# Turns of the identity between the tensor engine's first operations

**Profiler page.** How to read it: one execution, slowest core, us unless ns; L and a number is a source line. 1 busy time by engine, 2 the same in 40 slices (tenths; PEclk the granted TensorE clock), 3 DMA queues, 4 the chain that set the end, 5 groups by cost and what they waited for, 6 DMA issues and landing times.

```text
span 549.6 us, 10376 instructions
## 1 busy us (share of the span) xinstructions
PE 524.5 (95%) x3459; PEld 429.5 (78%) x3460; DVE 374.5 (68%) x682; ACT 279.6 (51%) x492; POOL 148.8 (27%) x138
## 2 busy tenths in 40 slices
PE   3999999999999999999999998999999999999994
PEld 1877667676777776658897787999999999999993
DVE  6886978788979797889986502574656555555552
ACT  3776767676767676676435211453433333333330
POOL 1387390918182733104001530000000001000000
PEclk9999999999999999999999999999999999999998
DMA  8624625252534116005914238337371455464741
GB/s 309 229 45 173 191 70 189 71 180 82 170 90 159 44 44 197 17 15 189 319 52 151 102 135 276 104 118 262 138 238 39 179 191 202 161 227 148 249 145 34
DMA packets 40584, 81.56 MB, mean 148 GB/s; under 512 B 5257, under 2 KB 13155, under 8 KB 40548
## 3 DMA queue, kind: packets, MB, share of 16 engines
q1 hardware_dynamic: 29296, 67.07, 36.6%
q10 hardware_dynamic: 9012, 7.74, 4.5%
q0 software_dynamic: 2240, 6.31, 3.0%
HBM read 66.47 MB, written 12.92 MB: 144 GB/s over the span
## 4 chain that ended last, share of the span: by engine, by line
PE 83%; DVE 6%; DMA 5%; ACT 2%; issue 2%; ACTq 0%; POOL 0%; SPq 0%; POOLq 0%; DVEq 0%
PE sq L1121 21%; PE misc L909 10%; PE pv L927 9%; PE pv L1134 5%; PE pv L1133 5%; PE pv L1138 5%; PE sq L898 3%; PE sq L899 2%; PE st L899 2%; PE st L898 2%; DVE prob L1232 1%; PE misc L1111 1%; DMA kk<-in_kkT 1%; DVE is_best L1211 1%; DMA shares<-by_query 1%
## 5 line engine op out<-in xcount | busy, mean ns | idle before, releaser
L1121 PEld LDWEIGHTS sq<-rowsT,w_sb 128*128 128x128 f32 x1024 | 116.7, 192 | 2.7 <-DVE rowsT L1444 1.5
L1121 PE MATMUL sq<-rowsT,w_sb 128*128 128x128 f32 x1024 | 117.0, 275 | 1.3 <-DVE rowsT L1444 1.3
L667 ACT ACTIVATE prob<-prob,row_min 128x768 f32<-128x768 f32 x96 | 89.4, 932 | 18.9 <-DVE prob L1232 18.5
L909 PEld LDWEIGHTS misc<-ident,prob 128*128 128x128 f32 x576 | 65.0, 141 | 34.2 <-issue 19.4
L909 PE MATMUL misc<-ident,prob 128*128 128x128 f32 x576 | 82.7, 277 | 6.1 <-DVE probT L1239 3.5
L1359 DVE TENSOR_TENSOR w_lo<-w_in,w_hi 128x1024 fp32r<-128x1024 f32 x64 | 74.4, 1220 | 6.0 <-ACT w_hi L791 5.6
L823 ACT ACTIVATE hidden_hi<-sq 128x512 fp32r<-128x512 f32 x32 | 19.2, 599 | 114.0 <-PE sq L1121 114.0
L1239 DVE COPY probT<-misc 128x384 f32<-128x384 f32 x96 | 53.3, 555 | 32.8 <-PE misc L909 32.7
L791 ACT ACTIVATE w_hi<-w_in 128x1024 fp32r<-128x1024 f32 x64 | 62.8, 1048 | 20.5 <-DMA w_in<-in_w 9.9
L927 PE MATMUL pv<-probT,v_tok 128*64 128x384 f32 x384 | 72.3, 498 | 0.7 <-ACT probT L659 0.7
L612 POOL DMA_INDIRECT out<-rows_out,tags x16 | 15.8, 985 | 203.1 <-DVE rows_out L1470 203.1
(11 more groups left out here) (216 smaller groups left out, 853.9 us busy)
## 6 DMA issues: line engine op xcount, KB each, us to landing
w_in<-in_w SPq DMA_DIRECT2D x32, 512.0 KB, 4.4
w_sb<-in_w SPq DMA_DIRECT2D x32, 512.0 KB, 3.4
qk<-in_qkT SPq DMA_DIRECT2D x8, 768.0 KB, 6.1
qq<-in_qqT SPq DMA_DIRECT2D x8, 768.0 KB, 4.3
kk<-in_kkT SPq DMA_DIRECT2D x8, 768.0 KB, 6.1
scattered<-blank SPq DMA_DIRECT2D x21, 257.0 KB, 6.3
rows_in<-scattered ACTq DMA_DIRECT2D x18, 257.0 KB, 4.0
v_tok<-in_v SPq DMA_DIRECT2D x16, 192.0 KB, 2.6
```

Source lines behind the costliest of these rows:

```text
L667: act.activation(p[:, :], p[:, :], ACT.Exp, scale=-1.0, bias=row_min[:, u % KEPT_MIN:u % KEPT_MIN + 1], accum_out=sums[k % 2][:, 2 * (j % ...
L909: mm = pe.transpose(misc[:, g, cols(j)], prob[u % KEPT][:, cols(3 * g + j)], ident[:, :])
L1121: mm = pe.matmul(banks[f // 4][:, (f % 4) * P:(f % 4 + 1) * P], w1_sb[r][:, c, f * P:(f + 1) * P], rowsT[:, c, :], start=(c == 0), stop=(c ...
```

**Starting point.**

- median of 3 runs: 553.11 us (552.29 to 554.84)
- profiled execution: 551.36 us, of which the span 549.6 us
- granted TensorE clock, whole span: 0.997
- PE busy (matmuls): 524.5 us, 95%
- PEld busy (weight loads): 429.5 us, 78%
- DVE busy: 374.5 us, 68%
- ACT busy: 279.6 us, 51%
- POOL busy: 148.8 us, 27%
- PE share of the chain that ended last: 83%

**Task.**

```python
def _attn_ref(q, k, v, centroids):            # 2 x 8 heads, 768 tokens, head_dim 64, 16 clusters
    q_n, k_n, c_n = (each divided by its norm + 1e-06)
    q_assign = np.argmax(np.einsum('bhsd,hcd->bhsc', q_n, c_n), axis=-1)
    k_assign = np.argmax(np.einsum('bhsd,hcd->bhsc', k_n, c_n), axis=-1)
    mask = q_assign[:, :, :, None] == k_assign[:, :, None, :]
    scores = np.where(mask, scale * np.matmul(q, k.transpose(0, 1, 3, 2)), -1000000000.0)
    attn = softmax(scores)
    return np.matmul(attn, v)

def reference(...):
    x = heads of _attn_ref side by side       # (2, 768, 512)
    x = (sigmoid(causal_conv(x, conv_w)) * (x @ w_val)) @ w_out
    # then one of 8 experts for each token: out = p[e] * (relu(x @ w1[e]) @ w2[e]);
    # a token whose local gate is >= 0.5 takes the expert of the token before it
```

**Modification.** A new helper turns the identity matrix into a bank of the scores (the second half of `st`), a given number of times. Nothing reads these results: the first scores that go to this bank overwrite them. It is called at four places of the tensor engine's program: 14 turns ahead of the turn of the centroids, 5 ahead of `clusters(0)`, 3 ahead of `turn_clusters(0)` and 9 ahead of `clusters(1)`. That is 31 turns of 128 columns. The other engines' programs are the same, and no wait is added or taken away.

```diff
         def _(pe):
+            def turn_for_nothing(count):
+
+                for _ in range(count):
+                    pe.transpose(banks[3][:, 0:P], ident[:, :], ident[:, :])
+
             pe.wait_ge(const_pool, 2)
+            turn_for_nothing(14)
             pe.wait_ge(cent_step, 7)
             pe.transpose(misc[:, 0, 0:P], cent_n[:, :, :].rearrange("p a d -> p (a d)"),
                          ident[:, :]).then_inc(centT_ready, 1)
...
+            turn_for_nothing(5)
             pe.wait_ge(cent_w_ready, 2)
             clusters(0)
+            turn_for_nothing(3)
             turn_clusters(0)
+            turn_for_nothing(9)
             clusters(1)
             turn_onehot(0)
             turn_clusters(1)
```

**Estimate beforehand.** The prediction took VectorE's sequence to bound the kernel up to the first scores and ScalarE behind them; 0 us there plus 0 to 0.4 us at the turns gave 0.2 us less, 552.9 us, between 551.4 and 554.3 us.

**After the run.** The edit hardly moved the run time (+0.42%).

The kernel with the turns takes 555.05 us (median of 20 runs, 551.24 to 559.6), against 553.15 us of the kernel before (20 runs, 551.52 to 554.84). The ratio is 1.0042, 95% interval 1.0026 to 1.0059: slower, by less than half a per cent as it stands. (The ratios in this document come from the fast runs alone, without those more than 1.5% above the shortest of their kernel, and are not quotients of the medians, which would be 1.0034 here.) The median lies outside the range of the prediction.

What follows compares the result with a forecast made beforehand.

Steps and rivals of the forecast that it cites:

- the faster pace finds nothing to shorten: Before the first scores at about 15 us, VectorE's unbroken sequence sets the path, then ScalarE's: 0 us gained before the scores.
- the 2.9 us that 16 faster matmuls were to bring at most: First four units: 16 score matmuls, each 0.18 us shorter, at most 2.9 us of PE work; all of it would give 550.2 us.
- the sum: First 21 us: 0 us before the first scores plus 0 to 0.4 us at the second unit's turns; 0.2 us less expected.
- the turns themselves might be too slow: Ahead of the first scores: the 14 delay the centroids, the 9 the second clusters, by an estimated 1 us; 554.1 us.
- The step that failed: From 21.83 us on, the engine was taken to be at the fast pace before as after; no gain or loss counted there.
- all 16 matmuls of the first four units shrink: First four units: the turns bring the faster pace before the first scores, so each score matmul falls from 0.52 to 0.34 us.

**Why the prediction was wrong.**

**The time** was forecast as 552.9 us, between 551.4 and 554.3 us. It came out at 555.05 us, slower by 0.42% (0.26 to 0.59%). The largest chance, 0.86, had been given to a change of less than 0.5%, and that holds; that the kernel would be a little faster does not.

**That the faster pace finds nothing to shorten** was right. The argument was that VectorE, in one sequence without a pause since the transfer of the keys, releases the first scores, and ScalarE what follows. The first scores started at 14.97 us instead of 15.07 us. In four traces of the changed kernel and in that with all pauses filled, a turn that attention makes once in every half step (that of `inverse`, at 208.31 us before) lies between 0.19 us early and 0.27 us late. Of the 2.9 us that 16 faster matmuls were to bring at most, nothing arrived. That bound was itself too high. It took the difference of the lengths (0.52 and 0.34 us), but the matmuls overlap: they start 0.32 us apart at the slow pace and 0.18 us at the fast one, which makes 2.2 us for 16. The range went wrong elsewhere, as the sum had counted only 0 to 0.4 us of it.

**That the turns themselves might be too slow**, named as the strongest way to a slower kernel, was not what happened. The 14 turns ended in time for the turn of the centroids (5.41 us, before 5.50 us), and the second clusters still waited for their transfer (11.60 us, before 11.71 us). With matmuls that really outlast the pauses, two of four columns for each turn, the first scores came at 21.05 us and the kernel took 558.85 us against 553.95 us.

**The step that failed** is the one that let the sum end there: that from 21.83 us on the engine runs at the fast pace before as after, with no term for anything behind. It takes for granted that a clock once raised stays up. The turns raise the clock at about 8 us, 12 us before it used to rise, into a stretch in which TensorE pauses for 1.1 us for a transfer, 0.6 us and 1.1 us for VectorE's one-hot rows, and 1.2 us for its reading of the scores. All four traces of the changed kernel show the granted clock at half for 3.4 to 6.8 us between 13.6 and 23.4 us; the trace of before has no such fall. TensorE had been busy for 1.85 of the 4 us ahead of one of them. So the forecast that all 16 matmuls of the first four units shrink failed too: in the first of these traces the last eight took 0.52 us as before. (The Trainium skill, in "TensorE: Matmul & The Clock Gate", section "HAM oscillation — how this bites in real kernels", tells of a kernel whose clock falls in the wait ahead of each burst of matmuls, so that each burst starts slow. Its waits, for transfers, are of 3 to 5 us. These traces agree in the kind, with matmuls of 0.52 us instead of 0.34 us, but here waits of 0.6 to 1.2 us, one after the other, were followed by a fall.)

**The main cause of the slower kernel**, as far as the runs show it, is that the turns raise the clock early and leave the pauses behind them open. With 9, 4 and 8 further turns ahead of the first scores and 9 and 5 behind the second and fourth unit's, the clock of the trace stays up through the first 25 us, and the kernel takes 552.81 us against 553.95 us before, 0.9974 (0.9962 to 0.9987), where the change alone gave 555.29 us, 1.0029 (1.0006 to 1.0053), beside it. The first 19 turns alone and the last 12 alone, pauses open, have an early fall in their traces and were slower too, by 0.34% and 0.25%. With one or the other half of the filling the single traces have no early fall, and the ratios are 1.0007 and 0.9986. So the loss went with the early fall in every group of runs. That the fall itself makes the loss is not shown, and the next part speaks against it.

**What stays open** is how the time is lost. The early fall costs next to nothing by 208 us in any trace of the changed kernel: a run with a fall from 13.6 to 20.4 us took 551.09 us. A fall further on does cost. Near 222 us TensorE waits for a small VectorE operation that lasts until a GpSimd operation of 4.6 us beside it ends. (The Trainium skill's "GPSIMD Engine Reference", section "Specifications", says that GpSimd shares its memory interfaces with VectorE, with contention for some VectorE instructions. The row fits that: 3.60 us for what takes 0.16 us elsewhere.) In four of eleven traces the clock fell behind this wait, and each of them lost 1.5 to 1.6 us at the fall: two of the changed kernel and one with the filling ahead of the scores only, behind 2.2 to 2.7 us, and that with two four-column matmuls for each turn, behind 1.72 us. In the other seven, waits of 0.62 to 2.13 us passed without a fall. The runs of the kernel before lie in groups near 551.5, 553.5 and 555.4 us with clocks of about 0.997, 0.994 and 0.992, as none, one or two such falls would make them; that is argued, as the one trace of it is of a short run.

It does not follow that the changed kernel has more late falls. Its mean granted clock was lower than that of before by 0.0028 to 0.0034 in the three comparisons that have both, which makes an estimated 3 to 4 us more at the half clock in each run (twice the difference, times 552 us), and the early fall alone lasts 3.4 to 6.8 us in the traces. Nor do the clocks explain the long runs: one of 559.18 us had a mean clock of 0.991, as had that of 551.09 us. A run of the changed kernel at 0.997, where there is room for hardly any fall but the one at the end that all traces have, took 553.97 us, while the 18 runs of the kernel before that have a clock of 0.997 or 0.998 on record took 552.18 us at most. The trace with the filling behind the scores only was 0.86 us late at 208 us without a fall. So part of the loss may come without the clock, from another order of the engines' work in the first units, and no run tests this by itself. No run over 556 us was caught in a trace of the changed kernel.

**What to carry to other kernels.**

Before adding work that only keeps the tensor engine busy, read what releases the first real matmul: here it was VectorE, and the faster pace brought nothing by 208 us. Such work cost 0.3 to 0.4% here while pauses were left open behind it, and no longer when they were filled. A clock raised early can be lost again in pauses of a microsecond that did no harm while it was low. Judge such a change by the spread and the clock of many runs: the profiled execution here was as short as that of before.

**What the runs showed of the hardware.**

- The granted clock in the windows reads 1.00 ahead of the first rise, while score matmuls take 0.52 us. A mean clock of 0.991 went with runs of 551.09 us and of 559.18 us: how much clock is lost says little about the time.
- A float32 matmul of four columns, with its weight load, takes 0.22 us at the slow pace (28 in 6.13 us), and each call makes two (31 calls, 62 matmuls in the trace); a turn of 128 columns took 0.23 us at the slow pace (14 in 3.25 us).
- A fall of the clock of 3.4 us behind 224 us, where TensorE is busy nearly throughout, cost 1.5 to 1.6 us; one of 6.8 us between 13.6 and 20.4 us, ahead of and in the first four units, cost nothing by 208 us.
- A VectorE operation on 6 columns lasted 2.02 to 4.10 us beside a GpSimd operation of 4.6 us, until that ended, and 0.16 us where it is shortest.
